# Attention's weighted sum: split f32r matmuls against plain float32 matmuls on column halves

### What is the reference?

```python
# q, k, v: (4, 8, 1152, 64), float32
q_pool = q.reshape(B, H, S // 2, 2, D).mean(axis=3)
scores = (1 / sqrt(D)) * q_pool @ k.transpose(0, 1, 3, 2)
attn = exp(scores - max(scores))
attn = attn / (sum(attn) + 1e-9)
x = attn @ v                          # the weighted sum: the part that changes
x = x.transpose(0, 2, 1, 3).reshape(B * S, H * D)
h = x @ w_in;   x = (h * cos(h)) @ w_out
h = x @ w2_in;  out = where(h > 0, h, exp(min(h, 0)) - 1) @ w2_out
```

### What was edited?

The probabilities and V stay unsplit, in plain float32. Each turned block of probabilities is copied once, the first of a tile's three by ScalarE and the other two by VectorE, into a buffer that is doubled over pairs. V is used as loaded, also doubled over pairs. Each key tile takes one matmul per head with 64 weight columns; head 0 writes PSUM rows 0 to 63 and head 1 rows 64 to 127, so the result needs one copy and no addition. In a slot all of the slot's key tiles of head 0 come first, then those of head 1. The whole weighted sum of a pair now runs in the next pair's slots. The loop over pairs is unrolled.

```diff
-            v_split = sb("v_split", [P, 2, KT, 2, D], f32r)
-            probs_hi = sb("probs_hi", [P, KT, 2 * SQ], f32r)
-            probs_lo = sb("probs_lo", [P, KT, 2 * SQ], f32r)
-            o_parts = sb("o_parts", [P, 2, NV])
+            v_raw = sb("v_raw", [P, 2, 2, KT, D])
+            probs_t = sb("probs_t", [P, 2, KT, 2 * SQ])
...
+            PV_AT = {0: (0, 0, 2), 1: (0, 2, 4), 2: (0, 4, 6), 3: (0, 6, KT),
+                     4: (1, 0, 2), 5: (1, 2, 4), 6: (1, 4, 6), 7: (1, 6, 8), 8: (1, 8, KT)}
...
-                    for kt in range(begin, end):
-                        for w, moving in enumerate((probs_hi, probs_lo)):
-                            last = nc.tensor.matmul(o_ps[:, 0:NV],
-                                                    v_split[:, hd, kt, :, :].rearrange("p a d -> p (a d)"),
-                                                    moving[:, kt, cols],
-                                                    start=(kt == 0 and w == 0), stop=(kt == KT - 1 and w == 1))
+                    for hd in range(2):
+                        for kt in range(begin, end):
+                            cols = slice(hd * SQ + half * NV, hd * SQ + (half + 1) * NV)
+                            last = nc.tensor.matmul(o_ps[hd * HALF:(hd + 1) * HALF, 0:NV],
+                                                    v_raw[:, p % 2, hd, kt, :], probs_t[:, p % 2, kt, cols],
+                                                    start=(kt == 0), stop=(kt == KT - 1))
...
-                    nc.scalar.activation(o_parts[own, 0, :], o_ps[own, 0:NV], ACT.Copy)
-                    nc.scalar.activation(o_parts[own, 1, :], o_ps[other, 0:NV], ACT.Copy)\
-                        .then_inc(o_copied, 1)
+                    nc.scalar.activation(x_flat[:, p * SQ + half * NV:p * SQ + (half + 1) * NV], o_ps[:, 0:NV],
+                                         ACT.Copy).then_inc(o_copied, 1)
...
-                    nc.vector.tensor_tensor(probs_lo[where],
-                                            ring_ps[:, at % RB, 0:3 * P].rearrange("p (c q) -> p c q", c=3),
-                                            probs_hi[where].bitcast(f32), ALU.subtract)\
-                        .then_inc(probs_lo_made, 1)
+                    nc.vector.tensor_copy(turned_tile(pair, n), turned_bank(at)).then_inc(probs_t_dve, 1)
...
-                with engine.Fori(1, PAIRS - 1) as p:
+                for p in range(-1, PAIRS + 1):
                     for i in range(QT):
                         slot(p, i)
```

More of the change, by code:

```diff
@@ L127, in attention_moe_kernel @@
             k_raw = sb("k_raw", [P, 2, KT, D])
-            v_raw = sb("v_raw", [P, 2, KT, D])
+            v_raw = sb("v_raw", [P, 2, 2, KT, D])
             q_raw = sb("q_raw", [P, QT, 2, D])
@@ L155, in attention_moe_kernel @@
             k_split_made = sem("k_split_made")
-            v_hi_made = sem("v_hi_made")
-            v_split_made = sem("v_split_made")
             q_sum_made = sem("q_sum_made")
@@ L171, in attention_moe_kernel, with exists @@
             probs_turned = sem("probs_turned")
-            probs_hi_made = sem("probs_hi_made")
-            probs_lo_made = sem("probs_lo_made")
+            probs_t_act = sem("probs_t_act")
+            probs_t_dve = sem("probs_t_dve")
             o_made = sem("o_made")
             o_copied = sem("o_copied")
-            o_added = sem("o_added")
             PREP_AT = {0: (0, 1, "k0 k1"), 1: (0, 1, "k2 q0"), 2: (0, 1, "q1 q2"),
                        5: (1, 0, "k0 k1"), 6: (1, 0, "k2 q0"), 7: (1, 0, "q1 q2")}
[L185 to L198, removed]
+            PV_AT = {0: (0, 0, 2), 1: (0, 2, 4), 2: (0, 4, 6), 3: (0, 6, KT),
+                     4: (1, 0, 2), 5: (1, 2, 4), 6: (1, 4, 6), 7: (1, 6, 8), 8: (1, 8, KT)}
+            PV_TILE = [6, QT - 1]
+            def exists(p):
+                return 0 <= p < PAIRS
             def slot_rounds(p, i):
@@ L213, in attention_moe_kernel, with wait_ring @@
             ROUNDS = ROUND_AT[QT - 1] + len(slot_rounds(0, QT - 1))
-            TAKEN = {"p": (probs_lo_made, TPR), "k": (k_ready, 2 * PREP), "q": (q_ready, 2 * PREP)}
-            def wait_ring(engine, p, at):
+            def wait_ring(p, at):
                 bank = at % RB
@@ L222, in wait_ring @@
                         p, at = p - 1, ROUNDS - 1 - (ROUNDS - 1 - bank) % RB
-                    if isinstance(p, int) and p < -1:
+                    if p < -1:
                         return
@@ L226, in wait_ring, with phases, probs_t_free, turned_tile @@
                     what, pair, n = slot_rounds(p, slot)[at - ROUND_AT[slot]]
[L227 to L237, removed]
-                with engine.Fori(1, PAIRS - 1) as p:
+                    if not exists(pair):
+                        continue
+                    if what == "k":
+                        nc.tensor.wait_ge(k_ready, 2 * PREP * pair + n + 1)
+                    elif what == "q":
+                        nc.tensor.wait_ge(q_ready, 2 * PREP * pair + n + 1)
+                    elif n % PR == 0:
+                        nc.tensor.wait_ge(probs_t_act, pair * QT + n // PR + 1)
+                    else:
+                        nc.tensor.wait_ge(probs_t_dve, (pair * QT + n // PR) * (PR - 1) + n % PR)
+                    return
+            def phases(slot):
+                for p in range(-1, PAIRS + 1):
                     for i in range(QT):
                         slot(p, i)
[L241 to L244, removed]
+            def probs_t_free(engine, pair, n):
+                if n // PR == 0:
+                    at_least(engine, o_made, 2 * (pair - 1))
+            def turned_tile(pair, n):
+                tile, r = n // PR, n % PR
+                return probs_t[:, pair % 2, 3 * r:3 * r + 3, tile * P:(tile + 1) * P]
+            def turned_bank(at):
+                return ring_ps[:, at % RB, 0:3 * P].rearrange("p (c q) -> p c q", c=3)
             block = mem.enter_context(nc.Block())
@@ L256, in load_v @@
                 def load_v(p, hd):
-                    at_least(sp, v_split_made, 2 * p - 2 + hd + 1)
-                    sp.dma_start(v_raw[:, hd, :, :].rearrange("p t d -> p (t d)"),
-                                 v_view[2 * p + hd, :, :]).then_inc(v_loaded[hd], 16)
+                    at_least(sp, o_made, 2 * (p - 1))
+                    sp.dma_start(v_raw[:, p % 2, hd, :, :].rearrange("p t d -> p (t d)"),
+                                 v_view[2 * p + hd, :, :]).then_inc(v_loaded[p % 2], 16)
                 def load_q(p):
@@ L270, in _ @@
                 load_k(0, 1)
-                def load_pair(p):
-                    if exists(p + 1, "k"):
+                for p in range(PAIRS):
+                    load_v(p, 0)
+                    load_v(p, 1)
+                    if exists(p + 1):
                         load_k(p + 1, 0)
-                    load_v(p, 0)
-                    if exists(p + 1, "q"):
                         load_q(p + 1)
                         load_k(p + 1, 1)
[L279 to L284, removed]
                 for n in range(2):
@@ L291, in _ @@
             def _(pool):
[L292 to L297, removed]
+                nc.gpsimd.memset(ident[:, :], 0.0).then_inc(ident_made, 1)
+                pool.wait_ge(ident_made, 1)
+                nc.gpsimd.affine_select(out=ident[:, :], in_=ident[:, :], compare_op=ALU.not_equal, fill=1.0,
+                                        base=0, pattern=[[-1, P]], channel_multiplier=1)\
+                    .then_inc(ident_made, 1)
                 pool.wait_ge(ident_made, 2)
@@ L323, in k_low @@
                         .then_inc(k_split_made, 1)
[L325 to L336, removed]
                 def sum_q(p):
@@ L362, in slot @@
                     pair, tile = (p, i - 1) if i else (p - 1, QT - 1)
-                    if exists(pair, "p"):
+                    if exists(pair):
                         pool.wait_ge(inverse_made, pair * QT + tile + 1)
@@ L368, in slot @@
                                                 ALU.mult, ALU.mult).then_inc(probs_made, 1)
[L369 to L378, removed]
+                    tasks = {0: [(k_high, 0), (sum_q,)], 1: [(k_low, 0)], 3: [(q_high,)], 4: [(q_low,)],
+                             6: [(k_high, 1)], 7: [(k_low, 1)]}
+                    for task, *which in tasks.get(i, []):
+                        by_dve = p + 1 == 0 and task in (sum_q, q_high, q_low)
+                        if exists(p + 1) and not by_dve:
+                            task(p + 1, *which)
+                phases(slot)
             @block.tensor
@@ L408, in turn @@
                             pe.wait_ge(probs_made, pair * QT + n // PR + 1)
-                        wait_ring(pe, p, at)
+                        wait_ring(p, at)
                         for c in range(3):
@@ L437, in turn, with weighted @@
                     last.then_inc(q_turned, 1)
-                def weighted(p, hd, half, begin, end):
-                    group = 4 * p + 2 * hd + half
```

(95 more changed lines are left out.)

### What did one profiled run look like?

How to read it: one execution, slowest core, us unless ns; L and a number is a source line. 1 busy time by engine, 2 the same in 40 slices (tenths; PEclk the granted TensorE clock), 3 DMA queues, 4 the chain that set the end, 5 groups by cost and what they waited for, 6 DMA issues and landing times.

```text
span 1397.9 us, 26075 instructions
## 1 busy us (share of the span) xinstructions
PE 1345.6 (96%) x8336; PEld 1275.7 (91%) x8336; DVE 964.2 (69%) x2004; ACT 806.3 (58%) x1665; POOL 583.7 (42%) x594
## 2 busy tenths in 40 slices
PE   6999999999999998799999999999999999999998
PEld 5999999999999997789999999998899999999997
DVE  5888888888888886798676777789534343433433
ACT  6989999899998896555343444455423232222322
POOL 5777777777777763672111111157311111111110
PEclk9999999999999999999999999999999999999999
DMA  3111111112111110330000000033000000000000
GB/s 119 52 51 51 51 51 53 57 51 58 52 51 51 51 47 1 106 98 23 1 0 0 0 0 0 0 91 109 28 1 23 1 23 0 23 0 23 0 23 23
DMA packets 52329, 50.34 MB, mean 36 GB/s; under 512 B 2880, under 2 KB 37696, under 8 KB 52288
## 3 DMA queue, kind: packets, MB, share of 16 engines
q1 hardware_dynamic: 52288, 49.82, 12.6%
HBM read 45.09 MB, written 4.72 MB: 36 GB/s over the span
## 4 chain that ended last, share of the span: by engine, by line
PE 49%; DVE 8%; POOL 1%; issue 1%; ACT 0%; POOLq 0%; DVEq 0%
PE y_ps L843 25%; PE h_ps L820 25%; DVE act_out L1011 3%; DVE act_out L1018 2%; POOL arg L793 1%; DVE act_out L1004 1%; DVE arg L993 1%; DVE act_out L1026 1%; ACT w_in_hi L955 0%; DVE x_lo L986 0%; POOL w_out_lo L778 0%; ACT L914 0%; DVE g_lo L1036 0%; POOL w_in_lo L778 0%; DVE stage L886 0%
## 5 line engine op out<-in xcount | busy, mean ns | idle before, releaser
L820 PE MATMUL h_ps<-x_hi,w_in_hi 128*128 128x384 f32 x768 | 259.1, 337 | 5.0 <-DVE x_lo L986 5.0
L820 PE MATMUL h_ps<-x_hi,w_in_lo 128*128 128x384 f32 x768 | 258.9, 337 | 0.0
L820 PE MATMUL h_ps<-x_lo,w_in_hi 128*128 128x384 f32 x768 | 258.4, 337 | 0.0
L367 POOL TENSOR_SCALAR probs<-probs,exp_inv 128x1152 f32<-128x1152 f32 x144 | 178.1, 1237 | 159.9 <-DVE exp_inv L561 159.9
L928 ACT ACTIVATE g_hi<-act_out 128x384 fp32r<-128x384 f32 x192 | 100.8, 525 | 245.4 <-DVE act_out L1026 204.8
L569 DVE TENSOR_SCALAR_CACHE_REDUCE probs<-score_ps 128x1152 f32<-128x1152 f32 x144 | 195.5, 1358 | 61.0 <-PE score_ps L398 57.8
L578 DVE TENSOR_TENSOR probs_lo<-ring_ps,probs_hi 128x384 fp32r<-128x384 f32 x432 | 223.3, 549 | 13.5 <-ACT probs_hi L479 10.7
L998 DVE TENSOR_SCALAR arg<-h_ps 128x384 f32<-128x384 f32 x96 | 53.5, 558 | 235.8 <-PE h_ps L820 235.8
L479 ACT ACTIVATE probs_hi<-ring_ps 128x384 fp32r<-128x384 f32 x432 | 192.2, 501 | 34.6 <-PE ring_ps L412 31.9
L412 PE MATMUL ring_ps<-ident,probs 128*128 128x128 f32 x1296 | 189.0, 280 | 13.5 <-POOL probs L367 10.1
L398 PE MATMUL score_ps<-k_t,q_t 128*128 128x384 f32 x960 | 193.2, 339 | 2.6 <-DVE probs L569 1.9
(11 more groups left out here) (69 smaller groups left out, 2747.1 us busy)
## 6 DMA issues: line engine op xcount, KB each, us to landing
k_raw<-in_k_dram SPq DMA_DIRECT2D x32, 288.0 KB, 2.8
q_raw<-in_q_dram SPq DMA_DIRECT2D x16, 576.0 KB, 4.4
v_raw<-in_v_dram SPq DMA_DIRECT2D x32, 288.0 KB, 2.8
stage<-in_moe_w_in_dram SPq DMA_DIRECT2D x32, 256.0 KB, 3.0
stage<-in_moe_w_out_dram SPq DMA_DIRECT2D x32, 256.0 KB, 2.6
out_dram<-stage SPq DMA_DIRECT2D x12, 192.0 KB, 2.1
out_dram<-stage SPq DMA_DIRECT2D x12, 128.0 KB, 2.3
out_dram<-stage SPq DMA_DIRECT2D x12, 64.0 KB, 1.8
```

The lines of the kernel that those rows point to most:

```text
L367: nc.gpsimd.tensor_scalar(probs[:, r, :], probs[:, r, :], exp_inv[:, r:r + 1], 1.0, ALU.mult, ALU.mult).then_inc(probs_made, 1)
L820: last = nc.tensor.matmul(h_ps[:, j % HR, 0:TB], w_in[w][:, c, j * P:(j + 1) * P], x_split[x][:, c, :], start=(i == 0), stop=(i == len(ste ...
```

### How long did it take before?

| | before |
|---|---|
| time, median of 3 runs | 1400.66 us (1399.81 to 1401.44) |
| profiled execution, span | 1397.9 us |
| TensorE matmul busy | 1345.6 us, 96% of the span |
| TensorE weight load busy | 1275.7 us, 91% |
| VectorE busy | 964.2 us, 69% |
| ScalarE busy | 806.3 us, 58% |
| GpSimd busy | 583.7 us, 42% |

### What did the forecast say?

The prediction took TensorE in attention as the bound: 36 float32 matmuls at 0.50 us, 8.5 us more a pair, 136 us over sixteen pairs. 1400.66 + 136 = 1537 us, less a few us, gave 1535 us, range 1460 to 1565 us.

### Faster or slower?

Run time went up by 3.2%.

The changed kernel takes 1444.22 us (median of four runs, 1443.31 to 1450.37) against 1400.89 us before: the ratio is 1.0318, 95% interval 1.0298 to 1.0338, so 43 us slower.

What follows compares the result with a forecast made beforehand.

Steps and rivals of the forecast that it cites:

- TensorE sets the pace, the others' savings count for nothing: In attention, TensorE is busy 333.46 of 340 us, so work taken from ScalarE, VectorE and GpSimd lies off the path.
- the price of one float32 matmul: In attention's weighted sum, four f32r streams of 0.13 us make 0.52 us, taken as 0.50 us per plain float32 matmul.
- The way to a faster kernel that the forecast named: Weighted sum: float32 matmuls at the transposes' price per column, 0.23 us each, 8.2 us a pair, about 1380 us; faster 0.16.
- 18 us a pair: Weighted sum in attention: 36 plain float32 matmuls of 0.50 us per pair of heads, 8.5 us more than before.
- The low end of the range: Weighted sum: heads' matmuls overlap only where one head's last meets the other's first; 27 units, 13.5 us a pair, 1465 us.

### Why was the prediction wrong?

**The main cause.** The kernel is 43 us slower because each of its 144 groups of weighted-sum matmuls (nine slots in each of 16 pairs of heads) makes TensorE stop twice, on the way into the column halves and on the way out. The next weights are loaded only 0.20 us after the last transpose has started and 0.34 us after the last weighted-sum matmul has started, together with the next matmul. In the kernel before, the first weighted-sum matmul starts 0.03 us after the last transpose, and the score matmul 0.13 us after the last weighted-sum matmul, with its weights loaded ahead of it. The two stops cost 0.34 us a group, about 49 us, against some 13 us that the change wins in the multiplying itself. Two experiments show it. In the changed kernel with plain float32 weights of 128 columns (no halves; its result mixes heads and tiles, so only its time counts) the four distances of starts at the edges of a group fell from 1112 to 771 ns, and no weight load waits without a cause any more; that kernel has the unrolled loop and the single copies too, so these do not cause the stops. And one small bfloat16 matmul in the upper column half, put ahead of each tile's scores in the kernel before, made it 26 us slower, while one with 128 columns cost 8 us, in bfloat16 and in f32r alike. The Trainium skill, on its page TensorEngine Tiling (Array Packing), section Tiling Modes under Key Properties, says that a change of tiling mode drains the TensorE. This trace agrees, with a weight load idle for 0.17 us on the way in and 0.44 us on the way out.

**Right: TensorE sets the pace, the others' savings count for nothing.** From 60 to 400 us TensorE stayed busy for 97% of the time, while VectorE, ScalarE and GpSimd lost 114, 138 and 77 us over the run without any effect that could be seen.

**Right: the price of one float32 matmul.** The forecast put it at 0.50 us for 288 columns, from four f32r streams. Standing alone, with 128 weight columns, it is two matmuls of 0.243 us, 0.485 us. The way to a faster kernel that the forecast named, a float32 matmul at the price per column of the float32 transposes (0.23 us for 288 columns), is out. The Trainium skill's page FP8 and Floating Point Precision, section TensorE Precision Notes, gives four passes for true float32; the trace comes near it, 0.485 us against 0.132 us for one f32r stream, 3.7 times.

**Wrong: "18 us a pair", because the halves were taken to run one after the other.** The forecast took a pair's 36 float32 matmuls one at a time, 36 x 0.50 = 18 us, and said that, since one head's matmuls of a slot all come first, at best the last of one head can pair with the first of the other. That is the step that failed. In eight of a pair's nine slots all of them pair: in a slot of two key tiles, 8 matmuls in the trace, they start in four steps of 0.24 us, two matmuls 13 ns apart, although all of head 0's were issued first. Only the slot of three key tiles falls short, eight steps in place of six; letting the heads take turns brought some 10 us (1433.59 us). So a pair's weighted sum costs 18 x 0.485 = 8.7 us and 0.6 us for that slot, 9.3 us, and not 18 us; before it was 72 x 0.132 = 9.5 us. The low end of the range, 27 units or 13.5 us a pair, was too high for the same reason.

**Missing: the stops.** They were no term of the sum of the forecast. With them the sum closes: per pair 8.7 - 9.5 = -0.8 us for the streams, +0.6 us for the long slot, 9 x 0.34 = +3.1 us for the stops, together 2.9 us; sixteen pairs make 46 us, and the trace has 46.8 us more in attention. TensorE's wait for the scaled probabilities, 8.5 us longer, hardly adds to that: the distances of starts from the matmul in front to the transposes of the probabilities, added up over attention, grew by only 3 us. Two errors of opposite sign, +8.7 us a pair for halves that were thought to wait and -3.1 us for stops that were not thought of, left a forecast of the right direction and three times the size. That the direction came true was luck: without the stops, streams and long slot together would have made the kernel some 3 us faster (an estimate, 16 x -0.2 us).

**Open.** A small f32r matmul with 64 columns in the lower half made no stop (1408.36 us, as its control with 128 columns). Whether such a matmul runs as a full-width one with idle columns, or whether only entering the upper half matters, no run tells; nor was a bfloat16 matmul with 64 columns tried in the lower half, so whether it was the lower half or f32r that spared the first one the stop isn't known. Why the small matmul in the upper half made TensorE lose 0.2 us and a group of the changed kernel 0.34 us is open too. Spreading the same work over four groups a pair was meant to price the stops by their number; it took 1453.55 us because TensorE then waited for the probabilities in the slots without a group, so its time gave no price, though the distances at the edges of its groups are those of nine groups (1120 against 1112 ns).

### What carries over to other kernels?

Column halves pay by the length of a stretch: two matmuls at a time save half of the streaming, and each way in and out costs about 0.34 us here. A group of four float32 matmuls takes 0.97 us in halves and 1.94 us one at a time, so against plain float32 at full width the halves paid even here (1444.22 against 1512.18 us). Against the split f32r matmuls of the kernel before they did not: those need 8 x 0.132 = 1.06 us, and 0.97 + 0.34 us is more. The stream alone gains only 0.02 us for each float32 matmul (0.243 against 2 x 0.132 us), so by these figures a group would have to hold some 16 of them to break even, an estimate that no run tried. When a change replaces one way of multiplying by another, look at the weight load row ahead of the first matmul of each kind: in the kernel before, it began when the last matmul in front of it started, and an `issue` wait (idle time for which the profile names no cause) that turns up there once per group is the first sign of a stop. Before making groups fewer and longer, see whether the slots without one are still long enough for the other engines' chain: with four groups a pair in place of nine, TensorE's waits ahead of the transposes rose from 17 to 34 us.

### What did the runs show of the hardware that was not expected?

- Matmuls for the two column halves run together even when four matmuls for one half are issued ahead of the other's (starts 13 ns apart, four steps of 0.24 us for 8). With six issued ahead, the other half's first started with the third (315.650 us beside 315.643 us).
- A plain float32 matmul stands as two matmuls and two weight loads in the trace, 0.243 us each for 288 columns; with one of 8 columns in each of 144 slots the way from the last weighted matmul to the second score matmul grew by 0.22 us, with its f32r control by 0.11 us.
- A bfloat16 matmul in the upper half with no more than 8 moving columns still stops TensorE twice: from the last matmul before it to the second after it 0.19 us more than with 128 weight columns in bfloat16, 0.21 us more than in f32r.
